# A linear-recurrence attention with two dense layers on TensorE: the fourth chunk's down-sweep moved behind the begin of the dense layers, low parts from PSUM, late weight pieces subtracted on GpSimd

## The edit

The last of the first three chunks has tables of its own: it takes no down-sweep, no start of K and Q and no first steps for the chunk behind it, and its up-sweep comes behind m5, m6 and k6. The turn of its y no longer waits for the first merge of the next chunk. In the first dense group, those steps of the fourth chunk stand in slots 0 to 4; its scores and those of the two chunks behind it start at slots 5, 19 and 33, 14 slots apart. In all groups, the low part of an expert piece is computed by VectorE from PSUM, max(h, 0) - high, instead of from a copy `act_t` that ScalarE wrote; TensorE's write to a PSUM buffer then waits for the low part of the piece two before. The low parts of the 15 late weight pieces are subtracted on GpSimd instead of VectorE.

```diff
--- before.py
+++ after.py
@@ -51,6 +51,21 @@
           6: ["k3", "q4", "k4", "m3", "+n3"], 7: ["m4", "+u0"], 8: ["q5", "+n4", "+u1", "+u2", "+u3"],
           9: ["+u4", "+u5", "+d6"], 10: ["k5", "q6", "k6", "m5", "m6", "+d5", "+d4", "+d3", "+d2"],
           11: ["+d1", "+d0"], 12: ["+w"], 13: ["+m0", "s"], 14: ["+q0", "+k0", "y"]}
+PE_OPEN = {1: ["s1", "s2"], 5: ["s3", "s4"], 8: ["s5", "s6"], 9: ["s7"], 10: ["t"], 11: ["z"], 13: ["x"]}
+ACT_OPEN = {1: ["x3", "k1"], 2: ["x4", "k2"], 4: ["n2"], 5: ["x5", "k3", "n3"], 6: ["x6", "k4"], 7: ["n4"],
+            8: ["x7", "k5"], 9: ["k6", "o"], 10: ["t"], 11: ["c"], 12: ["+x1"], 13: ["y", "s", "+k0", "+x2", "+n1"]}
+DVE_OPEN = {1: ["q1"], 2: ["k1", "q2", "k2", "m1", "m2"], 3: ["+n1"], 4: ["q3"], 5: ["+n2"],
+            6: ["k3", "q4", "k4", "m3"], 7: ["m4", "q5", "+n3"], 8: ["+n4", "+u0", "+u1", "+u2"],
+            9: ["k5", "q6", "k6", "m5", "m6"], 10: ["+u3", "+u4", "+u5", "+d6", "+d5", "+d4", "+d3", "+d2"],
+            11: ["+d1", "+d0"], 12: ["+w", "+m0"], 13: ["s", "+q0", "+k0", "y"]}
+OPEN_AT = (5, 19, 33)
+ACT_LAST = {0: ["k1"], 2: ["x3"], 3: ["n2"], 4: ["k2", "x4"], 5: ["k3", "x5", "n3"], 6: ["x6"], 7: ["k4", "n4"],
+            8: ["x7", "k5"], 10: ["k6", "o"], 11: ["t"], 12: ["c"], 14: ["y", "s"], 15: ["+n1"]}
+DVE_LAST = {0: ["q1"], 1: ["k1", "+n1"], 3: ["q2", "m1", "m2"], 4: ["k2", "q3", "+n2"], 5: ["k3", "q4"],
+            6: ["m3", "m4", "+n3"], 7: ["k4", "q5"], 8: ["k5", "q6"], 9: ["m5", "m6"],
+            10: ["k6", "+n4", "+u0", "+u1", "+u2", "+u3", "+u4", "+u5"], 13: ["s"], 14: ["y"]}
+DVE_HEAD = {0: ["d6", "d5", "d4", "d3", "d2"], 1: ["d1"], 2: ["d0"], 3: ["w"], 4: ["q0", "k0", "m0"]}
+ACT_HEAD = {4: ["x1"], 5: ["k0", "x2"]}
 POOL_AT = {5: ["+d"], 9: ["+t"]}
 SCANS = 3 * 14
 TOKENS = (slice(0, C // 2), slice(C // 2, C))
@@ -65,7 +80,7 @@
 FIRST = RW + RG // 2
 EARLY_AT = [None] * FIRST + [j for j in range(SL) if 4 <= j % SLC <= 12]
 LATE_AT = range(LAG, LAG + 2 * (SL - len(EARLY_AT)), 2)
-HEADS_AT = 6
+SP_AT = {0: ["v"], 6: ["h"]}
 STORE_AFTER = 2
 REST_AFTER = 3
 E_ = len(EARLY_AT)
@@ -81,6 +96,21 @@
 def next_of(slots, j):
 
     return next((i for i in range(j + 1, SL) if slots[i] == slots[j]), None)
+
+
+def steps_at(att, moe, j, steady, first, last, opening, head):
+
+    if not att:
+        return []
+    if not moe:
+        table = last if j // SLC == CT - 1 else first
+        return [(att[0], j // SLC, what) for what in table.get(j % SLC, [])]
+    if isinstance(moe[0], int) and moe == (0, 0):
+        steps = [(att[0], CT, what) for what in head.get(j, [])]
+        for k, at in enumerate(OPEN_AT):
+            steps += [(att[0], CT + k, what) for what in opening.get(j - at, [])]
+        return steps
+    return [(att[0], att[1] * CT + j // SLC, what) for what in steady.get(j % SLC, [])]
 
 
 def piece_at(moe, j):
@@ -348,13 +378,11 @@
                         for i in range(RA):
                             load_a(0, i)
                             load_b(0, i)
-                    if att and j % SLC == 0:
-                        c = att[1] * CT + j // SLC
-                        load_values(att[0], c)
-                    if att and j % SLC == HEADS_AT:
-                        nxt = follower(att[0], att[1] * CT + j // SLC)
-                        if nxt and follower(*nxt):
-                            load_heads(*follower(*nxt))
+                    for b_, c_, what in steps_at(att, moe, j, SP_AT, SP_AT, SP_AT, SP_AT, {}):
+                        if what == "v":
+                            load_values(b_, c_)
+                        elif follower(b_, c_) and follower(*follower(b_, c_)):
+                            load_heads(*follower(*follower(b_, c_)))
                     piece = piece_at(moe, j - (STORE_AFTER if moe else REST_AFTER + 1))
                     if piece is not None:
                         store_piece(piece)
@@ -438,10 +466,18 @@
                 else:
                     joins(n, c)
 
+            def split_low(j):
+
+                pool.wait_ge(w_hi, j + 1)
+                pool.tensor_tensor(halves_of(j)[:, :, 1], raw(j),
+                                   halves_of(j)[:, :, 0].bitcast(F32), ALU.subtract).then_inc(w_lo, 1)
+
             def phase(att, moe):
                 for j in range(SL):
-                    for what in POOL_AT.get(j % SLC, []) if att else []:
-                        attend(att[0], att[1] * CT + j // SLC, what)
+                    for step in steps_at(att, moe, j, POOL_AT, POOL_AT, POOL_AT, POOL_AT, {}):
+                        attend(*step)
+                    if moe and piece_at(moe, j) is not None:
+                        split_low(piece_at(moe, j))
 
             for what in ("d", "t"):
                 attend(0, 0, what)
@@ -550,16 +586,17 @@
                                 act.activation(x2t[:, 0, :, t * C:(t + 1) * C],
                                                ops[:, t, 0:DM].rearrange("p (k t) -> p k t", t=C),
                                                ACT.Copy).then_inc(x2_hi, 1)
-                            for what in ACT_AT.get(j % SLC, []) if att else []:
-                                attend(att[0], att[1] * CT + j // SLC, what)
+                            for step in steps_at(att, moe, j, ACT_AT, ACT_FIRST, ACT_LAST, ACT_OPEN, ACT_HEAD):
+                                attend(*step)
                         act.wait_ge(o_done, G * SL + j + 1)
                         act.wait_ge(h_done, G * SL + j + 1)
                         gate(hid[:, j % RH, 0], j)
-                        act.wait_ge(h_lo, floor(G * SL + j - RG + 1))
-                        gate(act_t[:, j % RG], j)
-                    if att and not (moe and j == J1):
-                        for what in (ACT_AT if moe else ACT_FIRST).get(j % SLC, []):
-                            attend(att[0], att[1] * CT + j // SLC, what)
+                        if j >= J1:
+                            act.wait_ge(h_lo, G * SL + j - RG + 1)
+                            gate(act_t[:, j % RG], j)
+                    if not (moe and j == J1):
+                        for step in steps_at(att, moe, j, ACT_AT, ACT_FIRST, ACT_LAST, ACT_OPEN, ACT_HEAD):
+                            attend(*step)
                     if not moe and piece_at(moe, j - REST_AFTER) is not None:
                         split_low(piece_at(moe, j - REST_AFTER))
                     if piece_at(moe, j) is not None:
@@ -574,7 +611,7 @@
 
                 h = hps[:, j % 2, 0:TB]
                 if j < J1:
-                    act.activation(to, h, ACT.Relu).then_inc(h_act, 1)
+                    act.activation(to, h, ACT.Relu).then_inc(h_act, 2)
                 else:
                     act.activation(to, h, ACT.Prelu, alpha=0.01).then_inc(h_act, 1)
 
@@ -736,6 +773,8 @@
                         dve.wait_ge(consts, CONSTS)
                     dve.wait_ge(y_done, floor(n))
                     dve.wait_ge(y_cpd, floor(n))
+                    if n == CT:
+                        dve.wait_ge(y_evd, n)
                 dve.wait_ge(sc_done, n * 8 + s + 1 + (s % 2 if s else 0))
                 dve.wait_ge(masked, floor(n * 7 + s))
                 dve.sem_inc(passed, 1)
@@ -853,20 +892,11 @@
                             x = x2t[:, :, :, t * C:(t + 1) * C]
                             dve.tensor_tensor(x[:, 1], ops[:, t, 0:DM].rearrange("p (k t) -> p k t", t=C),
                                               x[:, 0].bitcast(F32), ALU.subtract).then_inc(x2_rdy, 1)
-                    steps = (DVE_AT if moe else DVE_FIRST).get(j % SLC, []) if att else []
-                    for what in steps:
-                        attend(att[0], att[1] * CT + j // SLC, what)
-                    if moe and piece_at(moe, j - 1) is not None:
-                        split_low(piece_at(moe, j - 1))
+                    for step in steps_at(att, moe, j, DVE_AT, DVE_FIRST, DVE_LAST, DVE_OPEN, DVE_HEAD):
+                        attend(*step)
                 if att is None:
                     low(G, SL - 1)
                     rows(G)
-
-            def split_low(j):
-
-                dve.wait_ge(w_hi, j + 1)
-                dve.tensor_tensor(halves_of(j)[:, :, 1], raw(j),
-                                   halves_of(j)[:, :, 0].bitcast(F32), ALU.subtract).then_inc(w_lo, 1)
 
             def rows(G):
 
@@ -882,7 +912,11 @@
 
                 h = hid[:, j % RH]
                 dve.wait_ge(h_act, 2 * (G * SL + j + 1))
-                dve.tensor_tensor(h[:, 1], act_t[:, j % RG], h[:, 0].bitcast(F32), ALU.subtract).then_inc(h_lo, 1)
+                if j < J1:
+                    dve.scalar_tensor_tensor(h[:, 1], hps[:, j % 2, 0:TB], 0.0, h[:, 0].bitcast(F32), ALU.max, ALU.subtract)\
+                        .then_inc(h_lo, 1)
+                else:
+                    dve.tensor_tensor(h[:, 1], act_t[:, j % RG], h[:, 0].bitcast(F32), ALU.subtract).then_inc(h_lo, 1)
 
```

(25 more changed lines are left out.)

## The program it belongs to

```python
# q, k, v, a_re, a_im: (4, 8, 768, 48)
mag = np.sqrt(a_re * a_re + a_im * a_im)
scale = np.minimum(mag, 0.999) / (mag + 1e-06)
a_re_n, a_im_n = (a_re * scale, a_im * scale)
for t in range(S):
    ar, ai = (a_re_n[:, :, t, :, None], a_im_n[:, :, t, :, None])
    new_re = ar * S_re - ai * S_im
    new_im = ar * S_im + ai * S_re
    kv = np.einsum('bhd,bhe->bhde', k[:, :, t], v[:, :, t])
    S_re, S_im = (new_re + kv, new_im)
    y[:, :, t] = np.einsum('bhd,bhde->bhe', q[:, :, t], S_re)
# x: the 3072 tokens of y, 384 wide
p = domain_probs / (domain_probs.sum(-1, keepdims=True) + 1e-09)
for e in range(4):                       # w1[e]: 384x1024, w2[e]: 1024x384
    h = np.maximum(x @ w1[e], 0.0)
    out += p[:, e:e + 1] * (h @ w2[e])
h = out @ w_in                           # 384x2048
return np.maximum(0.01 * h, h) @ w_out   # 2048x384
```

## The kernel as it stood

| | before |
|---|---|
| median of 3 runs | 1678.42 us (1677.82 to 1679.35) |
| profiled execution | 1682.34 us, span 1680.6 us |
| TensorE matmul busy | 1599.5 us, 95% |
| VectorE busy | 1115.2 us, 66% |
| ScalarE busy | 775.2 us, 46% |
| GpSimd busy | 121.5 us, 7% |
| granted TensorE clock, mean | 0.987 |

### Profiler output for the unedited kernel

One profiled execution on the slowest core, in us unless ns is written; L12 is line 12 of the kernel. 1 busy time (PEld: TensorE's weight loads), 2 busy tenths in 40 slices (PEclk: granted clock), 3 DMA queues, 4 the chain that ended last, 5 costly groups with the idle time before them and its releaser, 6 DMA issues. The chain is left out here.

```text
span 1680.6 us, 48665 instructions
## 1 busy us (share of the span) xinstructions
PE 1599.5 (95%) x20022; PEld 1528.4 (91%) x20022; DVE 1115.2 (66%) x2391; ACT 775.2 (46%) x1556; POOL 121.5 (7%) x215
## 2 busy tenths in 40 slices
PE   4778999999999999999999999999999999999998
PEld 3556899999999999999999999999999999999998
DVE  7887868768768668578668577577677686622221
ACT  5765555544444544534535444444444444432232
POOL 2111001001001001011001010010010010000000
PEclk8988999999999999999999999999999999999999
DMA  8897899777757866767757767677667667578866
GB/s 287 275 373 267 299 333 357 270 220 226 251 164 234 276 194 203 253 202 237 255 163 255 224 214 243 198 225 258 205 224 235 209 220 227 165 225 266 254 223 194
DMA packets 176250, 403.52 MB, mean 240 GB/s; under 512 B 31648, under 2 KB 65440, under 8 KB 176032
## 3 DMA queue, kind: packets, MB, share of 16 engines
q1 hardware_dynamic: 176032, 400.42, 73.6%
HBM read 357.88 MB, written 42.47 MB: 238 GB/s over the span
## 5 line engine op out<-in xcount | busy, mean ns | idle before, releaser
L1037 PE MATMUL ops<-wb,hid 128*128 128x384 f32 x3456 | 666.4, 339 | 6.2 <-DMA wb<-split 4.2
L1037 PEld LDWEIGHTS ops<-wb,hid 128*128 128x128 f32 x3456 | 597.9, 188 | 13.2 <-DMA wb<-split 5.8
L885 DVE TENSOR_TENSOR hid<-act_t,hid 128x384 fp32r<-128x384 f32 x384 | 213.4, 556 | 361.1 <-ACT act_t L577 241.6
L1025 PE MATMUL hps<-xt,wa 128*128 128x384 f32 x2304 | 440.5, 336 | 1.7 <-DMA wa<-split 1.7
L1025 PEld LDWEIGHTS hps<-xt,wa 128*128 128x128 f32 x2304 | 403.1, 188 | 3.0 <-DMA wa<-split 2.0
L577 ACT ACTIVATE hid<-hps 128x384 fp32r<-128x384 f32 x256 | 125.6, 491 | 503.8 <-PE hps L1025 503.7
L921 PEld LDWEIGHTS sc<-qx,K 64*64 64x64 f32 x9984 | 164.8, 140 | 71.2 <-issue 58.7
L1025 PE MATMUL hps<-x2t,wa 128*128 128x384 f32 x1152 | 217.7, 335 | 5.8 <-issue 4.2
L921 PE MATMUL sc<-qx,K 64*64 64x32 f32 (+1 forms) x9984 | 177.2, 224 | 41.6 <-issue 24.8
L1025 PEld LDWEIGHTS hps<-x2t,wa 128*128 128x128 f32 x1152 | 200.2, 188 | 8.7 <-issue 8.7
L579 ACT ACTIVATE hid<-hps 128x384 fp32r<-128x384 f32 x128 | 62.8, 491 | 201.8 <-PE hps L1025 200.9
(11 more groups left out here) (108 smaller groups left out, 1287.3 us busy)
## 6 DMA issues: line engine op xcount, KB each, us to landing
wa<-split SPq DMA_DIRECT2D x384, 384.0 KB, 4.0
wb<-split SPq DMA_DIRECT2D x384, 384.0 KB, 3.8
split<-w_split SPq DMA_DIRECT2D x33, 768.0 KB, 6.0
ins<-heads_in SPq DMA_DIRECT2D x48, 512.0 KB, 6.4
split<-hid SPq DMA_DIRECT2D x15, 768.0 KB, 6.6
w_raw<-w SPq DMA_DIRECT2D x34, 192.0 KB, 5.8
act_t<-w SPq DMA_DIRECT2D x30, 192.0 KB, 6.2
vd<-values SPq DMA_DIRECT2D x24, 192.0 KB
```

The source lines that it names most:

```text
L885: dve.tensor_tensor(h[:, 1], act_t[:, j % RG], h[:, 0].bitcast(F32), ALU.subtract).then_inc(h_lo, 1)
L1025: mm = pe.matmul(hps[:, j % 2, 0:TB], w[:, a, k], x[:, c, k], start=(k + a + c == 0), stop=(k == KT_ - 1 and a == 1))
L1037: mm = pe.matmul(ops[:, t, 0:DM], hid[:, j % RH, a, t * C:(t + 1) * C], wb[:, j % RB, c], start=first and a + c == 0, stop=last and a == 1)
```

## Timing with the edit

New time over old: 1.0062, so slower.

The changed kernel took 1690.45 us (median of 4 runs, 1688.08 to 1692.87) where the kernel before took 1678.88 us beside it: a ratio of 1.0062, with a 95% interval of 1.0048 to 1.0075. It is slower by 0.6%. Its profiled execution took 1689.17 us, with a span of 1687.5 us.

A forecast was written before the change was run, and what follows sets the result against it. TensorE was taken to bound the kernel once the dense layers run. Saving 6.6 us of waits and about 1.2 us of slow clock, less 2 to 3 us of VectorE pacing, netted about 5.5 us: 1672.8 us, range 1668.0 to 1677.5.

The forecast's parts named there:

- The opening saves waits and some slow clock, 5.5 us net: Opening of the dense layers: 6.6 us of waits and about 1.2 us of slow clock saved, 2 to 3 given back.
- The three waits that were to go: Opening, TensorE: 1.77 us for VectorE's first merge, 3.17 for the last ScalarE weight split, 1.69 for a weight load.
- VectorE paces pieces 2 to 5 by 2 to 3 us: Opening: the down-sweep stands between low parts, and dense pieces wait for the low part two before, costing 2 to 3 us.
- credited the clock in the opening: Opening: 36 dense matmuls took 7.46 us where 9 take 1.72 pipelined later; about 1.2 us saved.
- In later groups no change: Later groups: low parts are done before the piece that would wait, and the saved ScalarE pass is off the path.
- GpSimd may block VectorE: Late weight pieces: fifteen longer POOL subtractions may cost VectorE more than the 0.95 us each that it is spared.
- The strongest way to the other side: VectorE, POOL-blocked with 14 slots, delivers low parts late; TensorE waits about half a microsecond in some 30 slots: 1684 us.

## Review

### Why the prediction was wrong

The prediction was 1672.8 us, faster by 0.3%; the kernel took 1690.45 us, slower by 0.6%.

The main cause of the slower time is the order of work on VectorE in the first dense group. The last scores of a chunk (s7) need the last masked merge into A (m6) on VectorE, and stand one slot behind the scores before them (s5, s6), as they did before. But the new table puts the large steps of the next chunk, n4, u0, u1 and u2, into the very slot of s5 and s6, ahead of k5, q6, k6, m5 and m6; before, u0 stood two slots and n4, u1 and u2 one slot ahead of s5 and s6. VectorE computed these four steps from 199.03 to 205.75 us, and TensorE waited 6.15 us for the merge; in the next two chunks it waited 4.33 and 3.03 us. With those four steps alone moved behind m6 the kernel took 1681.75 us, a ratio to the kernel before of 1.0008 instead of 1.0062: about 9 us of the loss. The same move in the kernel that subtracts on VectorE took the ratio from 1.0075 to 1.0017, about 10 us.

Point by point:

- *After the opening nothing of the first dense group changes.* This was the step that failed. The prediction never said it; it added the opening's gain to a rest taken as fixed. That group had new tables, with 14 slots for a chunk instead of 16, and each of its steps had other neighbours. Between the seventh piece and the first scores of the second dense group the changed kernel lost 20.5 us, 13.5 of them in the three waits for the merge. The slots of m6, s7 and the up-sweep could be read in the diff, and VectorE's rows of before would have priced them (here u0 without its last row of 0.42 us, and n4):

```profile
185.34 1.22 DVE L660 TENSOR_TENSOR n_mw<-turn 128x1024 f32<-128x1024 f32 x1
186.60 0.43 DVE L663 TENSOR_TENSOR turn<-n_mw 128x256 f32<-128x256 f32 x1
...
189.60 0.69 DVE L653 SCALAR_TENSOR_TENSOR T<-n_s,n_g 128x512 f32<-128x512 f32 x1 [0.30 <-ACT n_g L476]
```

- *The opening saves waits and some slow clock, 5.5 us net.* The direction was right, and the gain came for the most part from elsewhere. At the seventh dense piece the lead, less the postponed scores, was 8.06 us, and 5.2 to 7.6 us in three other kernels with the same opening. The three waits that were to go (1.77 for the turn of y, 3.17 for the last ScalarE weight split, 1.69 for a weight load) add up to 6.6 us; in their place TensorE waited 2.74 us until that same weight split had ended, 0.95 us for a weight load, and 0.21 and 1.13 us for low parts, 5.0 us in all. The other 5.2 us had been gained before the turn of y, where waits of 2.54 and 1.32 us within the third chunk fell to 0.35 and nothing; the forecast did not name them. That its 5.5 us lies near the measured lead is in part luck.
- *VectorE paces pieces 2 to 5 by 2 to 3 us.* It did, by 0.21 + 1.13 us.
- *A wait has a second price in the clock.* The forecast credited the clock in the opening and did not charge it later. The mean granted clock was nearly the same over the whole run (0.987 before, 0.982 after), but between 310 and 370 us it was 0.89 in the changed kernel and 1.00 before. The nine dense matmuls right behind the 6.15 us wait took 3.25 us, at a mean granted clock of 0.55 from 209 to 214 us, near the lower of TensorE's two levels, 1.2 GHz; at 2.4 GHz they take 1.72. That adds about 1.5 us to each of the three waits. The Trainium skill (TensorE: Matmul & The Clock Gate, Part 1: The HAM clock gate) gives the engine an effective clock of 1.2 GHz in its idle state and 2.4 GHz in its busy one. The trace agrees: nine such matmuls took 3.25 us behind the wait and 1.73 us from 217.35 us on.
- *In later groups no change.* Wrong, in the kernel's favour. From the first scores of the second dense group to the end the changed kernel took 5.6 us less than before (3.1 to 5.7 us less in five other kernels with the low parts from PSUM). With the low parts from PSUM alone, put into the kernel before, it took 1675.76 us, a ratio of 0.9973. That TensorE would not wait for low parts in these groups was right. ScalarE's spared pass was called off the path; yet in that kernel the total wait of scores behind 380 us fell from 11.0 to 6.6 us. That the spared pass is what did it fits, and was not tested by itself.
- *GpSimd may block VectorE.* It does, but it is not the main cause. Subtracting on VectorE again left the changed kernel at 1693.03 us (ratio 1.0075), with the three waits at 5.39, 3.67 and 3.03 us. In the kernel before with the low parts from PSUM, the same move to GpSimd cost 4.6 us (1680.39 against 1675.76). Single VectorE operations rose from 0.72 to 1.95 us and from 0.51 to 1.97 us while one of 1.8 to 2.8 us ran on GpSimd. The Trainium skill (SBUF — State Buffer, Who interferes with whom) states that a VectorE instruction with two SBUF inputs contends with a GpSimd instruction that reads SBUF, and (SBUF: two separate sides) that whichever starts first has the shared pair for its whole instruction while the other fully blocks. The traces agree: GpSimd's subtractions ended at 202.57 and 263.88 us, and the lengthened operations, which had begun inside them, ended 0.28 and 0.29 us later. Why the move costs 4.6 us beside the old tables and nothing that could be measured beside the new ones was not tested.
- *The strongest way to the other side.* VectorE being late was named, with 1684 us. The wait in it was the wrong one: low parts cost TensorE 0.21 and 1.13 us in the opening and 0.33 us later, and the merges ahead of s7 cost 13.5.

What stays open: with the order mended the kernel is still not faster than before, though the opening's 5 to 8 us and about 5 us from PSUM are in it. One more slot of distance for the second and third chunk (1679.77 us, 0.9995) or the subtractions back on VectorE (1683.01 us, 1.0017) can't be told from the order alone (1.0008). The waits of the packed chunks, 1.5 to 3 us each, are seen in the traces of these two; that the packing makes them is not shown, as a wider spacing was not tried.

### What to carry to other kernels

When a change frees time on a saturated engine, follow the gain to a marker that both versions share (here the first scores of the next group), and read every table that the change rewrites, not only the stretch that it is meant for. In an in-order engine, look for a long independent block placed ahead of a short one that another engine waits for: here 6.7 us of up-sweep ahead of a merge. A change of several parts should be priced part by part: here one part gave 4.6 us, one took them back, and the order of four steps cost 9 to 10.

### What the runs showed of the hardware that was not expected

Behind waits of 6.15, 4.33 and 3.03 us TensorE came back at the lower of its two levels: from 205 to 218 us the mean granted clock was 0.74, and nine dense matmuls took 3.25, 3.18 and 3.25 us instead of 1.72. A wait of 1.31 us in the kernel before had 3.11 us behind it as well. A subtraction of 128x768 on GpSimd took 1.82 to 2.75 us where VectorE takes 0.95. The block goes both ways: the longest one, 2.75 us, began at 199.82 us inside a VectorE operation that ended at 200.86, and was 0.9 us longer than the shortest.
